# A three-stage fused kernel whose first attention unit is written out per engine, with more buffers, keys and queries turned by chunks of 96 tokens, and other slots

**Profile.** The page is one execution under the profiler, slowest core; times in us unless marked ns, Lnnn a source line. Parts: engine busy times, 40 slices in busy tenths (PEclk is TensorE's granted clock), DMA queues, the critical chain, the costliest instruction groups (busy, mean ns, idle before and its releaser), DMA issues.

```text
span 875.0 us, 14501 instructions
## 1 busy us (share of the span) xinstructions
PE 815.6 (93%) x5944; PEld 739.8 (85%) x5944; DVE 458.9 (52%) x752; ACT 293.0 (33%) x575; POOL 240.5 (27%) x229
## 2 busy tenths in 40 slices
PE   5368899999999999999899999999899999999997
PEld 4357898999899899899899989999688888888886
DVE  5367865533533443453353353236557676656664
ACT  3244542322332223233232232235433443333322
POOL 3632343313343332334341332300311111111111
PEclk9999999999999999999999999999899999999999
DMA  8822242011033001014101000072200202001010
GB/s 177 268 54 91 72 115 55 2 31 28 28 92 74 29 14 45 28 25 115 42 1 31 1 28 10 1 267 97 76 1 0 97 1 73 0 1 49 1 48 25
DMA packets 81169, 47.93 MB, mean 55 GB/s; under 512 B 60880, under 2 KB 70096, under 8 KB 81104
## 3 DMA queue, kind: packets, MB, share of 16 engines
q1 hardware_dynamic: 81104, 47.01, 19.0%
HBM read 37.57 MB, written 9.44 MB: 54 GB/s over the span
## 4 chain that ended last, share of the span: by engine, by line
PE 81%; POOL 6%; DVE 4%; DMA 3%; ACT 3%; issue 2%; SPq 1%; POOLq 0%; DVEq 0%; ACTq 0%
PE psH L812 22%; PE psY L829 19%; PE psY L880 11%; PE psH L863 11%; PE psA L845 6%; DMA v_raw<-in_v_dram 3%; PE psA L748 2%; PE psA L722 2%; PE psA L735 2%; POOL x L631 1%; PE psA L709 1%; PE psA L672 1%; POOL v_raw L580 1%; POOL prob L588 1%; POOL vd L581 1%
## 5 line engine op out<-in xcount | busy, mean ns | idle before, releaser
L1311 DVE SCALAR_TENSOR_TENSOR h_lo<-psH,h_hi 128x288 fp32r<-128x288 f32 x128 | 58.1, 454 | 214.9 <-ACT h_hi L1096 214.0
L812 PE MATMUL psH<-xc_hi,w_hi 128*128 128x288 f32 x512 | 164.8, 322 | 0.0
L829 PE MATMUL psY<-h_hi,w_hi 128*128 128x288 f32 x512 | 158.0, 309 | 0.6
L812 PE MATMUL psH<-xc_hi,w_lo 128*128 128x288 f32 x512 | 153.3, 299 | 0.0
L812 PE MATMUL psH<-xc_lo,w_hi 128*128 128x288 f32 x512 | 152.2, 297 | 0.0
L829 PE MATMUL psY<-h_hi,w_lo 128*128 128x288 f32 x512 | 151.7, 296 | 0.0
L829 PE MATMUL psY<-h_lo,w_hi 128*128 128x288 f32 x512 | 151.7, 296 | 0.0
L1096 ACT ACTIVATE h_hi<-psH 128x288 fp32r<-128x288 f32 x128 | 52.6, 411 | 245.5 <-PE psH L812 245.5
L812 PEld LDWEIGHTS psH<-xc_hi,w_hi 128*128 128x128 f32 x512 | 98.4, 192 | 6.3 <-issue 1.9
L829 PEld LDWEIGHTS psY<-h_hi,w_hi 128*128 128x128 f32 x512 | 97.2, 190 | 5.4 <-DVE y_tmp L1249 2.0
L812 PEld LDWEIGHTS psH<-xc_lo,w_hi 128*128 128x128 f32 x512 | 99.3, 194 | 0.8
(11 more groups left out here) (154 smaller groups left out, 1461.3 us busy)
## 6 DMA issues: line engine op xcount, KB each, us to landing
w_raw<-in_moe_w_ch_dram SPq DMA_DIRECT2D x8, 1024.0 KB, 7.7
x_scratch<-x SPq DMA_DIRECT2D x8, 576.0 KB, 3.4
out_dram<-gate SPq DMA_DIRECT2D x18, 256.0 KB, 2.1
raw<-in_q_dram SPq DMA_DIRECT2D x56, 72.0 KB, 2.5
v_raw<-in_v_dram SPq DMA_DIRECT2D x13, 288.0 KB
raw<-in_k_dram SPq DMA_DIRECT2D x24, 144.0 KB, 2.5
v_win<-in_v_dram SPq DMA_DIRECT2D x15, 208.0 KB
x_sh<-x_scratch SPq DMA_DIRECT2D x3, 1026.0 KB, 6.2
```

What stands on the lines that cost most here:

```text
L812: ins = mm(psH[:, m % 2, 0:N], ws[a][:, kt, f * P:(f + 1) * P], xx[bb][:, kt], start=(kt == 0 and i == 0), stop=(kt == KT - 1 and i == 2))
L829: ins = mm(psY[:, d, 0:N], ws[a][:, f, d * P:(d + 1) * P], hs[bb][:, m % 2], start=(f == 0 and i == 0), stop=(f == NF1 - 1 and i == 2))
L1311: nc.vector.scalar_tensor_tensor(out=h_lo[:, m % 2], in0=psH[:, m % 2, 0:N], scalar=0.0, in1=h_hi[:, m % 2].bitcast(F32), op0=ALU.max, op1 ...
```

**Starting point.**

| What | Value |
|---|---|
| Median of 3 runs | 876.48 us (871.99 to 879.65) |
| The profiled execution: its time, its span | 876.85 us, 875.0 us |
| PE busy | 815.6 us (93%) |
| DVE, ACT, POOL busy | 458.9, 293.0, 240.5 us |

**Task.**

```python
# q, k, v: (4, 8, 576, 64); factor = 4; scale = 1 / sqrt(64)
q_d, k_d, v_d = (mean over groups of 4 tokens of q, k, v)
out_d = softmax(scale * q_d @ k_d.T) @ v_d          # 144 x 144 scores per head
mask = abs(pos_i - pos_j) < 4
out_local = softmax(where(mask, scale * q @ k.T, -1e9)) @ v
x = heads side by side of repeat(out_d, 4) + out_local   # (4, 576, 512)

xn = (x - mean(x)) / sqrt(var(x) + 1e-6) * g_ln
x = x + relu(xn @ w_ch1) @ w_ch2                    # 512 -> 2048 -> 512

x_prev = x shifted by one token, zero first
xk = mu_k * x + (1 - mu_k) * x_prev;  xr = mu_r * x + (1 - mu_r) * x_prev
k = relu(xk @ w_k)                                  # 512 -> 1024
out = sigmoid(xr @ w_r) * (k * k @ w_v)             # 1024 -> 512
```

**Change tried.** The attention of unit 0 no longer walks slots: each engine has its steps written out, with local scores of window 0 first, and the steps' PSUM pairs are named in a list. Its raw keys, queries, values and value windows, the coarse probabilities and two of the transposed probabilities have buffers of their own. Keys and queries are loaded and transposed by chunks of 96 tokens of all heads, no longer by heads of all tokens, through three raw buffers of one chunk; the keys of a batch take three turns, not four. The second quarter of the first weights is split after the lead. The sum over features is made by window. The steps of later units stand in other slots.

```diff
+    FIRST = [("Tk", 0, 0), ("Tq", 0, 1), ("S", 0, 2), ("Tk", 1, 3), ("Tq", 1, 0), ("S", 1, 1), ("S", 2, 2), ("Tk", 2, 3),
+             ("Sd", 0, 0), ("Sd", 1, 1), ("PT", 0, 2), ("PT", 1, 3), ("AV", 0, 2), ("PdT", 0, 0), ("AV", 1, 3),
+             ("PT", 2, 1), ("PdT", 1, 0), ("OD", 0, 1), ("OD", 1, 0), ("AV", 2, 1), ("M", 0, 0)]
+    N_FIRST = len(FIRST)
+
     SLOTS = 2 * NF1
-    LEAD = 60
-    START = [(-60, "Tk", 0), (-58, "Tk", 1), (-56, "Tq", 0), (-54, "Tk", 2), (-52, "Tk", 3), (-50, "Tq", 1),
-             (-48, "Sd", 0), (-46, "Sd", 1), (-44, "S", 0), (-40, "PdT", 0), (-39, "OD", 0), (-38, "S", 1),
-             (-36, "PdT", 1), (-35, "OD", 1), (-34, "S", 2), (-30, "PT", 0), (-28, "AV", 0), (-24, "PT", 1),
-             (-22, "AV", 1), (-18, "PT", 2), (-16, "AV", 2), (-10, "M", 0)]
-    LATER = [(-20, "Tk", 0), (-17, "Tk", 1), (-14, "Tk", 2), (-12, "Tk", 3), (-9, "Tq", 0), (-7, "Tq", 1),
-             (-2, "Sd", 0), (1, "Sd", 1), (3, "S", 0), (4, "PdT", 0), (6, "OD", 0), (7, "S", 1), (8, "PdT", 1),
-             (9, "OD", 1), (10, "S", 2), (11, "PT", 0), (13, "AV", 0), (14, "PT", 1), (16, "AV", 1), (17, "PT", 2),
-             (19, "AV", 2), (21, "M", 0), (27, "V", 0)]
-    OWN = [(5, "R", 0)]
-
-    steps = [(s, kind, 0, n) for s, kind, n in START]
+    LEAD = 24
+    LATER = [(-17, "Tk", 0), (-14, "Tk", 1), (-11, "Tk", 2), (-9, "Tq", 0), (-6, "Tq", 1), (2, "Sd", 0), (4, "Sd", 1),
+             (6, "S", 0), (7, "PdT", 0), (9, "S", 1), (10, "OD", 0), (11, "PdT", 1), (12, "S", 2), (13, "OD", 1),
+             (14, "PT", 0), (16, "AV", 0), (17, "PT", 1), (19, "AV", 1), (20, "PT", 2), (22, "AV", 2), (24, "M", 0)]
+    OWN = [(0, "V", 0), (8, "R", 0)]
+
+    TURN = {"Tk": [(0, 1), (2, 3), (4, 5)], "Tq": [(0,), (1, 2)]}
+
+    later = []
     for u in range(1, NU):
-        steps += [(SLOTS * (u - 1) + s, kind, u, n) for s, kind, n in LATER if kind != "Tk" or u % 2 == 0]
+        later += [(SLOTS * (u - 1) + s, kind, u, n) for s, kind, n in LATER if kind != "Tk" or u % 2 == 0]
     for u in range(NU):
-        steps += [(SLOTS * u + s, kind, u, n) for s, kind, n in OWN + [(0, "V", 0)][u:]]
-    steps.sort(key=lambda x: x[0])
-    place_of = {x[1:]: i for i, x in enumerate(steps)}
-    turns = [x[1:] for x in steps if x[1] in ("Tk", "Tq")]
+        later += [(SLOTS * u + s, kind, u, n) for s, kind, n in OWN]
+    later.sort(key=lambda x: x[0])
+    steps = [(kind, 0, n) for kind, n, _ in FIRST] + [x[1:] for x in later]
+    place_of = {x: i for i, x in enumerate(steps)}
+    turns = [x for x in steps if x[0] in ("Tk", "Tq")]
     turn_of = {x: i for i, x in enumerate(turns)}
-    PIECES = {"Tk": 2, "Tq": 4}
-    N_FIRST = sum(s < 0 and u == 0 for s, _, u, _ in steps)
+    N_TURN0 = sum(u == 0 for _, u, _ in turns)
+
+    chunks = [(what, u, c, i) for i, (what, u, n) in enumerate(turns) if u for c in TURN[what][n]]
+    RAW = 3
 
     def pair_at(i):
-
-        return i % 4 if i < N_FIRST else 0
+        return FIRST[i][2] if i < N_FIRST else 0
 
     def steps_at(slot):
-        return [x[1:] for x in steps if x[0] == slot]
...
-    V_SUM = {-45: (0, 0), -43: (0, 1), -42: (0, 2), -41: (0, 3)}
+    V_SUM = {}
     for b in range(1, B):
         for g, s in enumerate((17, 19, 21, 23)):
             V_SUM[SLOTS * (2 * b - 2) + s] = (b, g)
 
 
-    W1_START = {-27: 0, -14: 1}
     W1_M = {1: [(2, 0), (2, 1)], 2: [(2, 2), (2, 3)], 5: [(3, 0), (3, 1)], 6: [(3, 2), (3, 3)]}
...
 
         def wait_turn_in(eng, what, u, n):
             i = turn_of[what, u, n]
...
+            def load_chunk(what, u, c, to, signal):
+                t0 = c * W if what == "Tk" else u % 2 * N + c * W
+                src = (k if what == "Tk" else q)[u // 2, :, t0:t0 + W, :]
+                sp.dma_start(to.rearrange("y (h d) -> y h d", d=D), src.rearrange("h y d -> y h d")).then_inc(signal, 16)
+
+            def load_first(what, n, x):
+                load_chunk(what, 0, TURN[what][n][x], turn_source(what, 0, n, x), first_in[turn_of[what, 0, n]])
+
+            def load_later(j):
+                if j >= RAW:
+                    sp.wait_ge(turned, chunks[j - RAW][3] + 1)
+                load_chunk(*chunks[j][0:3], raw[0:W, j % RAW], raw_in[j % RAW])
...
-            for what, n in (("Tk", 0), ("Tk", 1), ("Tq", 0), ("Tk", 2), ("Tk", 3), ("Tq", 1)):
-                load_turn(what, 0, n)
-            for g in range(4):
-                load_v_sum(0, g)
+            load_first("Tk", 0, 0)
+            load_first("Tk", 0, 1)
+            load_first("Tq", 0, 0)
+            load_v_sum(0, 0)
+            load_first("Tk", 1, 0)
+            load_first("Tk", 1, 1)
+            load_first("Tq", 1, 0)
+            load_first("Tq", 1, 1)
+            load_first("Tk", 2, 0)
+            load_first("Tk", 2, 1)
+            load_v_sum(0, 1)
+            load_window(0)
+            load_v_sum(0, 2)
+            load_window(1)
+            load_v_sum(0, 3)
+            load_window(2)
             with nc.allow_non_contiguous_dma(reason="small parameter columns"):
                 for i, vec in enumerate((g_ln, mu_k, mu_r)):
                     sp.dma_start(params[:, i * KT:(i + 1) * KT], vec.rearrange("(k p) -> p k", p=P)).then_inc(params_in, 16)
...
             load_w1(0)
             load_w1(1)
-            for x_ in turns[6:8]:
-                load_turn(*x_)
+            for j in range(RAW):
+                load_later(j)
+            load_window(3)
+            load_window(4)
+            load_w2(0)
             load_w1(2)
             load_w1(3)
-            load_w2(0)
+            load_v_sum(1, 0)
             for slot in range(-LEAD, SLOTS * NU):
                 for kind, u, n in steps_at(slot):
...
+                    if kind in ("Tk", "Tq"):
+                        for j, (_, _, _, i) in enumerate(chunks):
+                            if i == turn_of[kind, u, n] and j + RAW < len(chunks):
+                                load_later(j + RAW)
+                    if kind == "AV" and NW_U * u + n + 2 < NWIN:
+                        load_window(NW_U * u + n + 2)
...
+                w = NW_U * u + n
+                pool.wait_ge(x_made, w + 1)
+                if u >= 1 and n == 0:
                     pool.wait_ge(var_done, u)
-                chain(nc.gpsimd.tensor_tensor(xs[:], x[:, u % 2, 0:2], x[:, u % 2, 2:4], ALU.add))
-                nc.gpsimd.tensor_tensor(xs[:, 0], xs[:, 0], xs[:, 1], ALU.add).then_inc(xs_made, 1)
+                at = slice(n * W, (n + 1) * W)
+                chain(nc.gpsimd.tensor_tensor(xs[:, :, at], x[:, u % 2, 0:2, at], x[:, u % 2, 2:4, at], ALU.add))
+                nc.gpsimd.tensor_tensor(xs[:, 0, at], xs[:, 0, at], xs[:, 1, at], ALU.add).then_inc(x_summed, 1)
 
...
+            sub(0, 0)
+            v_sum(0, 0)
+            sub(0, 1)
+            v_sum(0, 1)
+            norm(0, 0)
+            sub(0, 2)
+            norm(0, 1)
+            norm_d(0, 0)
+            v_sum(0, 2)
+            norm_d(0, 1)
+            norm(0, 2)
+            v_sum(0, 3)
+            for n in range(NW_U):
+                x_sum(0, n)
+            sq_sum(0)
             for slot in range(-LEAD, SLOTS * NU):
...
-                src = turn_source(what, u, n).rearrange("p x t h d -> p x t (h d)")
-                for half in range(2):
-                    for t in range(TP):
-                        ins = nc.tensor.transpose(pairs[pair_at(i)][:, half, t * W:(t + 1) * W], src[:, half, t, :], ident[0:W, 0:W])
+                for x in range(len(TURN[what][n])):
+                    src = turn_source(what, u, n, x)
+                    for j in range(KT):
+                        ins = nc.tensor.transpose(pairs[pair_at(i)][:, x, j * W:(j + 1) * W], src[:, j * P:(j + 1) * P], ident[0:W, 0:W])
                 ins.then_inc(turned, 1)
...
-                pe.wait_ge(summed, max(turn_of["Tq", u, n], turn_of["Tk", 2 * b, 2 * n + 1]) + 1)
+                pe.wait_ge(summed, max(turn_of["Tq", u, 1], turn_of["Tk", 2 * b, 2]) + 1)
...
-                pe.wait_ge(turn_out, max(turn_of["Tq", u, 1], turn_of["Tk", u // 2 * 2, 3]) + 1)
+                q_turn, k_turn = (min(n, 1), min(n, 1)) if u == 0 else (1, 2)
+                pe.wait_ge(turn_out, max(turn_of["Tq", u, q_turn], turn_of["Tk", u // 2 * 2, k_turn]) + 1)
...
             def up_b(m):
                 u, f = divmod(m, NF1)
-                if f == 0:
-                    pe.wait_ge(x_lo, 2 * u + 2)
...
                     pe.wait_ge(h_split, m - 1)
                 ws, xx = (w1_hi, w1_lo), (xc_hi[:, u % 2], xc_lo[:, u % 2])
                 for kt in range(KT):
+                    if f == 0 and kt % 2 == 0:
+                        pe.wait_ge(x_lo, 2 * u + kt // 2 + 1)
                     for i, (a, bb) in enumerate(prods):
...
+            turn("Tk", 0, 0)
+            turn("Tq", 0, 0)
+            scores(0, 0)
+            turn("Tk", 0, 1)
+            turn("Tq", 0, 1)
+            scores(0, 1)
+            scores(0, 2)
+            turn("Tk", 0, 2)
+            scores_d(0, 0)
```

(193 more changed lines are left out.)

73 lines of the change are left out of this document (23 added, 50 removed).

**Effect.** Run time went down by 3.4%.

The kernel after the change took 845.35 us (844.85 to 845.50), beside 874.76 us for the kernel before in the same comparison: a ratio of 0.9657 (0.961 to 0.9704), or 29.4 us less. The forecast was 854 us.

A forecast was written before the change was run, and what follows sets the result against it. TensorE, 93% busy with an unchanged number of matmuls, bounds the kernel, so only its waits can shrink: 876.5 - 19 (lead) + 1 (later split) - 5 (loop) = 853.5 us. Predicted 854 us, range 845 to 864 us.

The forecast's parts named there:

- The step on the loop: In seven units, scores wait 1.7 us each for coarse exponentials; moving the coarse scores saves 5 of 11.8 us.
- The reason given for the wait: Coarse scores move from slots -2 and 1 to 2 and 4, away from VectorE's y scaling; most of the wait vanishes.
- The step on the lead: Before the first expert matmul: first scores at 7 to 8 us, expert matmuls near 45 us, 19 us less.
- GpSimd's 20 us: In the lead: six local passes, four value sums, two small passes, about 20 us; with 4 us of waits, ending near 32 us.
- The 1 us for the later split of the second quarter: Splitting the second quarter of the first weights moves behind the lead and gives back about 1 us.

**Why the prediction was right in its direction and too small in its size.**

The prediction was 854 us, and 845.35 us were measured: faster, as forecast, but by 29.4 us, not by 22.5 us. Its two large terms both missed, in opposite directions. The lead was to give 19 us less 1 us taken back, and gave 12.3 us up to the first hidden block. The loop, the seven units behind it, was to give 5 us, and gave 19.5 us.

**The main cause.** In the units' loop the first local scores stood two slots behind the second coarse scores, whose maximum had to wait on VectorE for the scaling of the last unit's output (the y scaling). On the one PSUM pair TensorE then stood still in seven units, 11.8 us in all. With the new slots alone, which take the scaling out from between the two, and the turns in slots where nothing else stands, the kernel took 858.9 us beside 874.06 us: 15.2 us of the gain, with the old lead. In its profile the loop is 17.4 us shorter and that wait is 0.9 us. The lead, the chunks and the buffers on top of that give a further 13.5 us, down to 845.35 us.

**The step on the loop failed.** It counted 5 of the 11.8 us that TensorE waited for the coarse exponentials, for fear that shifted slots open smaller waits. The wait fell from 11.8 to 1.0 us, 10.8 us less, and in units 1 to 6 of the new kernel TensorE has no wait above 0.15 us at all. Two things beside it were not in the sum:

- In units 0, 2 and 4 the variance of the next unit waited for GpSimd (0.17, 1.46 and 0.44 us before, 2.1 us in all). It now stands at slot 0 of the next unit, and waits no more from unit 1 on.
- From the second to the third copy of the hidden block, units 1 and 3 took 7.8 and 7.9 us before, and units 2, 4, 5 and 6 took 6.4 us. Two steps at the end of unit 2 took 10.2 us, not the 7.6 us of unit 4, and 1.0 us of these 2.6 us is the longer wait of the variance (1.46 beside 0.44 us). In all three places the granted clock was lower: part of each stretch ran at 1.2 GHz and not at 2.4 GHz. Together the clock is 4.5 us of the profiled execution (1.4, 1.5 and 1.6). After the change the granted clock is 1.00 from 61.7 us to the end of the loop. The windows of the kernel before (from:to, their length, TensorE busy, granted clock, DMA share, GB/s):

```profile
140.00:160.00 20.00, 18.22 (x146) 0.91 0.09 31
...
280.00:300.00 20.00, 18.20 (x136) 0.88 0.09 31
```

and of the kernel after:

```profile
140.00:160.00 20.00, 20.00 (x201) 1.00 0.01 2
```

In the kernel before TensorE was busy 18.2 of 20 us in both stretches with the lower clock; after the change it is busy 20 of 20. The three terms are 17.4 of the loop's 19.5 us; where the other 2.1 us went was not followed. The same wait of 1.69 us stands in units 2, 4, 5 and 6 too, where the clock did not fall, so a wait does not bring it down each time. Of the kernels profiled, those with the seven waits had three to five such falls from 72 us to the end of the loop. With the waits gone, four kernels had none, and one had a single fall behind a wait of 3.38 us. The timed runs of the kernel before spread over 7.7 us and those of the kernel after over 0.65 us, which fits a cost that comes and goes. That the waits bring the clock down was not tried by itself.

**The reason given for the wait held, only its size was off.** The prediction said that the wait goes because the coarse scores move away from the y scaling. The second coarse scores and the first local ones are two slots apart before (1 and 3) and after (4 and 6), so it is not their distance that the change made larger; with the same distance the wait fell from 11.8 to 1.0 us once the y scaling stands ahead of the second coarse scores. With the coarse scores put back at slots -2 and 1 and the local scores left at slot 6, five slots away, units 1 to 6 stayed within 0.5 us of the new kernel too. So the y scaling in VectorE's queue costs only where the step behind it comes too soon: either moving the pair away from it or giving it room is enough.

**The step on the lead was right in kind and too large.** The first scores were to start at 7 to 8 us and start at 7.80 us. With all turns put back ahead of the first scores the kernel took 850.11 us: that early start is worth 4.8 us. The expert matmuls were to start near 45 us and start at 50.03 us, 14.1 us earlier than before and not 19 us. Of the 5 us that are missing, 4.1 us lie in GpSimd's chain: the value sums were to end near 32 us and end at 36.1 us. Its first pass and its last sum:

```profile
11.66 1.52 POOL L628 TENSOR_TENSOR prob<-prob,top 96x800 f32<-96x800 f32 x1 [8.32 <-DVE top L1273]
...
35.38 0.73 POOL L611 TENSOR_TENSOR vd<-v_first 72x256 f32<-72x256 f32 x1
```

The prediction let GpSimd's 20 us begin with the scores, at about 8 us (8 + 20 + 4 is its 32 us), and left out that the scores themselves (1.65 us), the masking and the maximum (0.99 and 0.98 us) come first, so that GpSimd begins at 11.66 us: 3.7 us. The passes and sums took 19.5 us, as forecast, and the waits for VectorE 4.9 us, not 4 us. In these waits are small VectorE operations that stood still while GpSimd worked. The timeline of VectorE and GpSimd in the kernel after:

```profile
17.46 1.57 POOL L628 TENSOR_TENSOR prob<-prob,top 96x832 f32<-96x832 f32 x1 [2.25 <-DVE top L1273]
...
18.31 0.75 DVE L1282 TENSOR_SCALAR tot<-tot 96x8 f32<-96x8 f32 x1
...
22.50 1.57 POOL L628 TENSOR_TENSOR prob<-prob,top 96x832 f32<-96x832 f32 x1
...
22.79 1.31 DVE L1243 TENSOR_SCALAR bias_d<-top_d 72x4 f32<-72x4 f32 x1
...
25.53 1.57 POOL L633 TENSOR_TENSOR prob<-prob,tot 96x832 f32<-96x832 f32 x1 [1.46 <-DVE tot L1283]
...
26.12 1.01 DVE L1243 TENSOR_SCALAR bias_d<-top_d 72x4 f32<-72x4 f32 x1
```

Each of the three ends 0.03 us behind GpSimd's operation (19.06, 24.10 and 27.13 us beside 19.03, 24.07 and 27.10 us). The shortest of their kind take 0.17 us, so 2.6 us went there (0.58, 1.14, 0.84), on the chain of waits that leads to the value sums. The Trainium skill, SBUF — State Buffer, section "SBUF: two separate sides", says that VectorE in some of its modes and GpSimd share a pair of ports under an exclusive lock, and that the later one stands still for the whole of the other's instruction. The ends above agree with it.

The split of the first weights stood in no term of the prediction for the lead. ScalarE does it behind its last copy of turned coarse probabilities, at 37.18 us, VectorE from 37.94 us, and the first output sum comes behind it:

```profile
37.94 2.74 DVE L1326 SCALAR_TENSOR_TENSOR w_lo<-w_raw,params,w_hi 128x512 fp32r<-128x512 f32 x4 [7.06 <-ACT w_hi L1074]
...
40.59 1.01 DVE L1295 TENSOR_TENSOR x<-psY,odT 128x384 f32<-128x384 f32 x2
...
41.22 0.59 POOL L641 TENSOR_TENSOR xs<-x 128x192 f32<-128x192 f32 x1 [5.11 <-DVE x L1295]
```

The first output sum also needs both coarse products, which TensorE ends at 38.85 us. So this order costs at most 1.7 us, by an estimate from these times (40.59 less 38.85); it was not tried.

**The 1 us for the later split of the second quarter was about right:** TensorE ends the first hidden block near 53.3 us and ScalarE copies it at 54.67 us, behind the splits, 1.4 us later. From the first expert matmul to that copy the kernel before took 2.8 us and the new one takes 4.6 us, which brings the 14.1 us down to 12.3 us.

**What the parts do alone.** The gains do not add. The new lead, chunks and sums by window with the old slots took 878.24 us beside 874.06 us, no gain at all, although their first hidden block came 6.9 us earlier. Unit 0 was 5.9 us longer than before the change, unit 4 3.1 us, and TensorE waited 8.0 us for the squares' sum of GpSimd, where it had waited 2.1 us for it; in unit 4 a stretch at the lower clock is part of the loss (about 1.8 us). The sums by window put more operations on GpSimd, and with the variance moved to the next unit the new kernel has time for them; this was read from the rows and not tried. With the coarse scores alone put back at their old slots, the first hidden block came 4.8 us later, so the old slots cost the lead too. So the slots are worth 32.9 us under the new lead (878.24 less 845.35) and 15.2 us under the old one.

**What to carry to other kernels.**

Where an in-order list weaves a chain over several engines into the work of one, look up in each unit which slot two dependent steps have between them, and count what stands in the other engines' queues in between: here the wait that went when coarse and local scores, still two slots apart, moved off the slots in which VectorE scales the last unit's output was 10.9 of the 17.4 us that the new slots took off the loop, and the slots by themselves (15.2 us) gave more than the rebuilt lead on top of them (13.5 us). A wait row of 11.8 us stood beside a gain of 15.2 us, since other waits and the clock moved with it; count the whole row when the new order gives the releaser room. Do not judge a part of such a change alone without looking where its neighbours' slots fall: with turns in the same slots as steps of the same PSUM pair, one unit took 82.0 us and not 74.8 us, part of it at a lower clock, and two others took 71.4 and 71.3 us and not 69.0 us.

**What the runs showed of the hardware that was not expected.**

The lead runs at the lower clock, also where the profile's granted clock reads 1.00. The rows of TensorE in the kernel after have the same eight transposes of 96 columns three times, where the granted clock reads 1.00, 0.50 and 1.00:

```profile
4.75 1.51 PE L717 MATMUL psA<-ident,k_first 96*128 96x96 f32 x8 [4.75 <-DMA k_first<-in_k_dram]
...
48.82 1.51 PE L717 MATMUL psA<-ident,raw 96*128 96x96 f32 x8 [0.66 <-ACT qT L998]
...
93.06 0.82 PE L717 MATMUL psA<-ident,raw 96*128 96x96 f32 x8
```

The first eight take as long as those at 1.2 GHz, and the last half of that. In the kernel with the coarse scores alone put back at their old slots, the window up to 60 us reads 1.00, and the expert matmuls in it start 0.24 us apart:

```profile
50.00:60.00 10.00, 5.21 (x27) 1.00 0.90 289
...
54.09 0.44 PE L860 MATMUL psH<-xc_lo,w_hi 128*128 128x288 f32 x1
54.33 0.44 PE L860 MATMUL psH<-xc_hi,w_lo 128*128 128x288 f32 x1
```

These matmuls start 0.24 us apart where the granted clock reads 0.50 (50.42 and 50.66 us in the kernel after), and 0.13 us apart in its loop, at 2.4 GHz. The Trainium skill, TensorE: Matmul & The Clock Gate, section "Wait — 56ns, not 53.3ns?", gives the distance of back-to-back matmuls as the columns over 1.2 GHz at the lower level, which for 288 columns is an estimate of 0.24 us, and the trace agrees. So the figure of 1.00 at the start of these profiles is not what TensorE had, and the distances of like matmuls tell the clock there. By them both leads ran at 1.2 GHz nearly throughout. The new kernel's transposes at 16.58 us took 1.21 us, between the two levels, and the granted clock then read 0.50 from 20.7 to 61.7 us. That includes a stretch in which TensorE was busy without a gap:

```profile
56.00:60.00 4.00, 4.00 (x22) 0.50 1.02 380
```

What the lower clock costs the lead was not tried.
